# Attention on TensorE: batches of two units, values stationary in column halves, row sums from ScalarE

**Profile.** One profiled execution on the slowest core, in us unless ns is written; L12 is line 12 of the kernel. 1 busy time (PEld: TensorE's weight loads), 2 busy tenths in 40 slices (PEclk: granted clock), 3 DMA queues, 4 the chain that ended last, 5 costly groups with the idle time before them and its releaser, 6 DMA issues.

```text
span 507.1 us, 6940 instructions
## 1 busy us (share of the span) xinstructions
PE 487.4 (96%) x2616; PEld 417.1 (82%) x2616; DVE 181.4 (36%) x496; ACT 150.7 (30%) x302; POOL 116.6 (23%) x121
## 2 busy tenths in 40 slices
PE   4999999999999999999999999999859999999997
PEld 2888878888998888888888888888649998899995
DVE  5455555532642121241110511123794025405130
ACT  2566665532741010030010310023431212421121
POOL 6994222231424223140000400001463000500000
PEclk9999999999999999999999999999999999999999
DMA  8944444402431111100000000022000010010002
GB/s 324 317 158 162 168 163 176 145 3 62 131 120 63 60 45 41 41 1 0 1 1 1 0 0 0 0 83 93 2 0 0 21 42 1 21 43 0 2 21 105
DMA packets 13616, 33.16 MB, mean 65 GB/s; under 512 B 1552, under 2 KB 3088, under 8 KB 13584
## 3 DMA queue, kind: packets, MB, share of 16 engines
q1 hardware_dynamic: 13440, 31.96, 18.4%
q10 hardware_dynamic: 144, 0.79, 0.4%
HBM read 29.59 MB, written 3.15 MB: 65 GB/s over the span
## 4 chain that ended last, share of the span: by engine, by line
PE 92%; DVE 4%; ACT 2%; issue 1%; DMA 1%; DVEq 0%
PE ps L387 24%; PE ps L389 24%; PE ps L388 24%; PE ps L1095 8%; PE ps L1070 6%; PE ps L1060 6%; DVE wsp_l L382 1%; PE ps L1144 1%; DMA n_words<-in_n_both 1%; DVE stats L1002 1%; DVE V L1011 1%; ACT Vn_h L693 0%; DVE xsum L974 0%; DVE wo_h L377 0%; ACT V L678 0%
## 5 line engine op out<-in xcount | busy, mean ns | idle before, releaser
L986 DVE SCALAR_TENSOR_TENSOR R_l<-ps,R_h 128x512 fp32r<-128x512 f32 x36 | 24.9, 692 | 133.9 <-ACT R_h L665 133.9
L665 ACT ACTIVATE R_h<-ps 128x512 fp32r<-128x512 f32 x36 | 21.4, 596 | 132.6 <-PE ps L389 132.6
L389 PE MATMUL ps<-UT_h,wc_l 128*128 (+1 forms) x144 | 56.1, 390 | 0.0
L388 PE MATMUL ps<-UT_l,wc_h 128*128 (+1 forms) x144 | 56.1, 389 | 0.0
L387 PE MATMUL ps<-UT_h,wc_h 128*128 (+1 forms) x144 | 56.0, 389 | 0.0
L822 DVE CUSTOM_DVE_ANT_0 score<-ps,bias 128x256 f32<-128x256 f32 x96 | 36.9, 422 | 40.7 <-PE ps L1070 40.7
L1095 PE MATMUL ps<-vv,probT 128*128 128x65 f32 x384 | 48.2, 269 | 0.0
L571 POOL TENSOR_TENSOR UT_l<-xsum,UT_h 128x512 f32 (+1 forms) x12 | 16.1, 1349 | 137.5 <-ACT UT_h L656 137.5
L603 ACT ACTIVATE prob<-score,neg_max 128x256 f32<-128x256 f32 x96 | 43.0, 498 | 15.0 <-DVE neg_max L822 15.0
L1095 PEld LDWEIGHTS ps<-vv,probT 128*128 128x128 f32 x384 | 46.8, 193 | 0.0
L1070 PE MATMUL ps<-kk,qT 64*128 64x256 f32 x192 | 34.9, 444 | 6.5 <-DMA qT<-in_q_pairs 6.5
(11 more groups left out here) (128 smaller groups left out, 917.0 us busy)
## 6 DMA issues: line engine op xcount, KB each, us to landing
vv<-in_v_pairs SPq DMA_DIRECT2D x8, 780.0 KB, 4.4
kk<-in_k_pairs SPq DMA_DIRECT2D x7, 768.0 KB, 4.9
staged<-in_moe_w_ch SPq DMA_DIRECT2D x19, 256.0 KB, 3.5
qT<-in_q_pairs SPq DMA_DIRECT2D x8, 384.0 KB, 3.2
out<-out_sb SPq DMA_DIRECT2D x12, 256.0 KB, 2.0
staged<-in_moe_w_spatial SPq DMA_DIRECT2D x9, 256.0 KB, 2.7
staged<-in_moe_w_in SPq DMA_DIRECT2D x8, 256.0 KB, 2.7
staged<-in_moe_w_tok SPq DMA_DIRECT2D x6, 256.0 KB, 9.9
```

The source lines that it names most:

```text
L388: pe.matmul(o, a[0], b[1], start=False, stop=False, skip_group_check=True)
L389: return pe.matmul(o, a[1], b[0], start=False, stop=stop, skip_group_check=True)
L665: act.activation(R[0][:, f % 3, :], ps[:, 4 + f % 4, :], ACT.Relu).then_inc(ring_hi, 1)
L986: dve.scalar_tensor_tensor(out=R[1][:, f % 3, :], in0=ps[:, 4 + f % 4, :], scalar=0.0, in1=R[0][:, f % 3, :].bitcast(F32), op0=ALU.max, op ...
```

**Old kernel.**

| what | before |
|---|---|
| time, median of 3 runs | 588.33 us (588.16 to 591.17) |
| the profiled execution's own time | 508.95 us |
| its span | 507.1 us |
| granted TensorE clock, mean | 0.997 |
| busy: PE / PEld / DVE / ACT / POOL | 487.4 / 417.1 / 181.4 / 150.7 / 116.6 us |
| the chain that ended last | PE 92%, DVE 4%, ACT 2%, issue 1%, DMA 1% |

**Reference program.**

```python
scores = scale * np.matmul(q, k.transpose(0, 1, 3, 2))
rel = pos[:, None] - pos[None, :]
is_global = pos[None, :] < int(n_global)                 # 8
is_local = (rel >= 0) & (rel < int(n_local))             # 96
keep = is_global | is_local
dist = np.where(is_global & ~is_local, float(n_local), np.abs(rel))
scores = np.where(keep, scores + -slopes * dist, -1000000000.0)
a = np.exp(scores - max(scores)); a = a / (sum(a) + 1e-09)
x = np.matmul(a, v)                                      # [B, S, 512] after the heads are joined
u = x + (relu(x^T @ w_tok1) @ w_tok2)^T                  # then
x = u + relu(u @ w_ch1) @ w_ch2                          # and a gated block with a layer norm
```

**Change tried.** Two units of one pair are a batch, 24 in all. The values of one head (128 keys x 64) are now the stationary operand, with output in PSUM partitions 0 to 63 for one head and 64 to 127 for the other, and the turned probabilities stream. The result stands with the head size along the partitions, is copied to SBUF by ScalarE, and is turned back by TensorE. The row sums come from the exponential's accumulator on ScalarE, and VectorE inverts them once for a pair of heads. The first tile of each pair looks at 128 keys instead of 256. The probabilities are written over the scores. The first tiles of queries and keys are loaded by transfers of their own, and ScalarE makes a part of the bias of the first two heads.

```diff
+        def tile_keys(t):
+            return (0, 1) if t == 0 else (2 * t - 1, 2)
 # SyncE and ScalarE: first loads
-            sp.dma_start(qT[:, 0, :], qp[0, 0, :, :]).then_inc(qk_landed[0], 16)
+            sp.dma_start(qT[:, 0, 0:2 * P], qp[0, 0, :, 0:2 * P]).then_inc(qk_first, 16)
+            sp.dma_start(qT[:, 0, 2 * P:S], qp[0, 0, :, 2 * P:S]).then_inc(qk_landed[0], 16)
-            act.dma_start(kk[:, 0, :, :], kp[0, 0, :, :, :]).then_inc(qk_landed[0], 16)
+            act.dma_start(kk[:, 0, 0:3 * P], kp[0, 0, :, 0:3 * P]).then_inc(qk_first, 16)
+            act.dma_start(kk[:, 0, 3 * P:KB_PAIR * P], kp[0, 0, :, 3 * P:KB_PAIR * P]).then_inc(qk_landed[0], 16)
+            act.wait_ge(dist_ready, 1)
+            for h in range(2):
+                act.activation(bias[:, h, P:3 * P], dist[:, P:3 * P], ACT.Copy, scale=...).then_inc(bias_first, 1)
 # ScalarE
-                    act.activation(prob[:, u, h, :], score[:, u, h, :], ACT.Exp, bias=neg_max[:, u, h:h + 1],
-                                   scale=-1.0).then_inc(probs_ready, 1)
+                    p = prob[:, i % 2, u, h, 0:width]
+                    act.activation(p, p, ACT.Exp, bias=neg_max[:, i % 2, u, h:h + 1], scale=-1.0,
+                                   accum_out=den[:, n % 2, j, u, h:h + 1]).then_inc(probs_ready, 1)
+            def copy_out(i):
+                act.wait_ge(o_ready, i + 1)
+                wait(act, xt_ready, i - 1)
+                act.activation(oT[:, i % 2, :, :], ps[:, OT, 0:2 * P].rearrange("p (u k) -> p u k", u=2), ACT.Copy).then_inc(ot_copied, 1)
+                copy_probs(0)
+                for i in range(BATCHES):
+                    if i >= 1:
+                        copy_out(i - 1)
+                    if i + 2 < BATCHES:
+                        exps(i + 2, 0)
+                    if i + 1 < BATCHES:
+                        copy_probs(i + 1)
+                    if i + 2 < BATCHES:
+                        exps(i + 2, 1)
+                copy_out(BATCHES - 1)
 # VectorE
-                add_eps, invert: from the column of ones, once for three units
+            def invert(n):
+                dve.wait_ge(probs_ready, 4 * PB * (n + 1))
+                dve.tensor_scalar(recip[:, n % 2, :, :, :], den[:, n % 2, :, :, :], 1e-09, None, ALU.add)
...
+                dve.reciprocal(recip[:, n % 2, :, :, :], recip[:, n % 2, :, :, :]).then_inc(den_ready, 1)
+            def write_x(i):
+                dve.wait_ge(xt_ready, i + 1)
+                dve.tensor_tensor(X32[:, tile:tile + 2, hp * P:(hp + 1) * P]..., ps[:, XT, 0:2 * P]..., recip..., ALU.mult)
 # TensorE
-                for h in range(2):
-                    for blk in range(2):
-                        last = pe.matmul(ps[:, OB + g // GROUP % 2, o + h * (Dh + 1):o + (h + 1) * (Dh + 1)],
-                                         probT[:, g % 2, (2 * h + blk) * P:(2 * h + blk + 1) * P], vv[:, buf, t, blk, h, :],
-                                         start=blk == 0, stop=blk == 1)
+                for u in range(2):
+                    pe.wait_ge((pt_copied_act, pt_copied_dve)[u], i + 1)
+                    first, blocks = tile_keys(2 * j + u)
+                    o = u * P
+                    for blk in range(blocks):
+                        for h in range(2):
+                            last = pe.matmul(ps[Dh * h:Dh * (h + 1), OT, o:o + P], vv[:, buf, first + blk, h, :],
+                                             probT[:, i % 2, u, (2 * h + blk) * P:(2 * h + blk + 1) * P],
+                                             start=blk == 0, stop=blk == blocks - 1)
+            def turn_back(i):
+                pe.wait_ge(ot_copied, i + 1)
+                wait(pe, x_written, i)
+                for u in range(2):
+                    last = tr(ps[:, XT, u * P:(u + 1) * P], oT[:, i % 2, u, :])
+                last.then_inc(xt_ready, 1)
-                for g in range(UNITS):
-                    if g + 2 < UNITS:
-                        scores(g + 2)
-                    if g + 1 < UNITS:
-                        transpose_probs(g + 1)
-                    values(g)
+                for i in range(BATCHES):
+                    if i + 2 < BATCHES:
+                        scores(i + 2)
+                    if i + 1 < BATCHES:
+                        transpose_probs(i + 1)
+                    if i >= 1:
+                        turn_back(i - 1)
+                    values(i)
+                turn_back(BATCHES - 1)
```

More of the change, by code:

```diff
@@ L36, in build @@
     UNITS = PAIRS * NT
-    GROUP = 3
-    GROUPS = UNITS // GROUP
+    PB = NT // 2
+    BATCHES = PAIRS * PB
+    KB_PAIR = 2 * NT - 1
     GK = 32
@@ L42, in build @@
     NEG = -1000000000.0
-    assert B == 2 and Dh == 64 and D == CH and FG == CH and NT == 6 and TB == 2 and NT % 2 == 0 and NT % GROUP == 0
+    assert B == 2 and Dh == 64 and D == CH and FG == CH and NT == 6 and TB == 2 and NT % 2 == 0 and PB == 3
     ctx = ExitStack()
@@ L128, in build @@
         qT = ar("qT", [P, 2, S], F32)
[L129 to L136, removed]
+        kk = ar("kk", [P, 2, KB_PAIR * P], F32)
+        vv = ar("vv", [P, 2, KB_PAIR, 2, Dh], F32)
+        prob = ar("prob", [P, 2, 2, 2, 2 * P], F32)
+        at_pt = at_b + 48 * KB
+        ar = region(at_pt)
+        probT = ar("probT", [P, 2, 2, 4 * P], F32)
+        oT = ar("oT", [P, 2, 2, P], F32)
+        dist = ar("dist", [P, 3 * P], F32)
+        scratch = region(at_pt)
         rel_i = scratch("rel_i", [P, 2 * P], I32)
@@ L182, in build @@
         bias_ready = sem("bias_ready")
+        bias_first = sem("bias_first")
+        qk_first = sem("qk_first")
         pe_passed = sem("pe_passed")
@@ L192, in build @@
         o_ready = sem("o_ready")
+        ot_copied = sem("ot_copied")
+        xt_ready = sem("xt_ready")
         den_ready = sem("den_ready")
@@ L389, in three, with place @@
             return pe.matmul(o, a[1], b[0], start=False, stop=stop, skip_group_check=True)
[L391 to L405, removed]
+        def place(i):
+            n, j = divmod(i, PB)
+            return n, n % 2, j, n // HP, n % HP
+        def tile_keys(t):
+            return (0, 1) if t == 0 else (2 * t - 1, 2)
         X2_LAST = [2, 3, 0, 1]
@@ L465, in _ @@
                                              .rearrange("a c d p -> (a c d) p")).then_inc(a_landed, 16)
[L466 to L473, removed]
+                                k_all = kp[bass.ds(b, 1), bass.ds(hp, 1), rows, :].rearrange("a c d k -> (a c d) k")
+                                sp.dma_start(a_kT[:, 0:P], k_all[:, 0:P]).then_inc(a_landed, 16)
+                                sp.dma_start(a_kT[:, P:S].rearrange("d (t p) -> d t p", p=P),
+                                             k_all[:, P:KB_PAIR * P].rearrange("d (t w) -> d t w", w=2 * P)[:, :, 0:P])\
+                                    .then_inc(a_landed, 16)
+                                v_all = vp[bass.ds(b, 1), bass.ds(hp, 1), :, :, h, :].rearrange("a c p t d -> (a c p) t d")
+                                sp.dma_start(a_v[:, 0:1, :], v_all[:, 0:1, :]).then_inc(a_landed, 16)
+                                sp.dma_start(a_v[:, 1:NT, :], v_all[:, 1:KB_PAIR:2, :]).then_inc(a_landed, 16)
             for s in range(EARLY_END, WSP):
@@ L541, in _ @@
                 first_pieces()
-                for G in range(GROUPS):
+                for G in range(BATCHES):
                     pool.wait_ge(x_written, G + 1)
-                    split_group(G)
+                    split_batch(G)
             with pool.Else():
-                pool.wait_ge(probs_ready, 4)
+                pool.wait_ge(probs_ready, 8)
                 for buf in range(2):
@@ new lines, in _, with exps @@
+            for h in range(2):
+                act.activation(bias[:, h, P:3 * P], dist[:, P:3 * P], ACT.Copy, scale=-(2.0 ** (-8.0 * (h + 1) / H)) / SCALE)\
+                   .then_inc(bias_first, 1)
+            def exps(i, u):
+                n, buf, j, b, hp = place(i)
+                width = P * tile_keys(2 * j + u)[1]
+                if j == 0 and u == 0:
+                    wait(act, den_ready, 2 * (n - 1))
+                for h in range(2):
+                    act.wait_ge(scores_read, 4 * i + 2 * u + h + 1)
+                    p = prob[:, i % 2, u, h, 0:width]
+                    act.activation(p, p, ACT.Exp, bias=neg_max[:, i % 2, u, h:h + 1], scale=-1.0,
+                                   accum_out=den[:, n % 2, j, u, h:h + 1]).then_inc(probs_ready, 1)
@@ new lines, in copy_probs @@
+            def copy_probs(i):
+                n, buf, j, b, hp = place(i)
+                act.wait_ge(pt_ready, 2 * i + 1)
+                wait(act, o_ready, i - 1)
+                width = P * tile_keys(2 * j)[1]
+                act.activation(probT[:, i % 2, 0, :].rearrange("p (h k) -> p h k", h=2)[:, :, 0:width],
+                               ps[:, PT, :].rearrange("p (h k) -> p h k", h=2)[:, :, 0:width], ACT.Copy)\
+                   .then_inc(pt_copied_act, 1)
```

(190 more changed lines are left out.)

83 lines of the change are left out of this document (24 added, 59 removed).

**After the run.** Faster: a run takes 4.5% less time than it did.

| what | before | after |
|---|---|---|
| time, median | 588.22 us (lowest of 10: 508.57) | 485.89 us (484.46 to 486.36, 10 runs) |
| ratio of the undisturbed runs, 95% interval | | 0.9546 (0.9524 to 0.9568) |
| span of the profiled execution | 507.1 us | 482.2 us |
| granted TensorE clock, mean | 0.997 | 0.993 |

The change is worth 4.5%, about 23 us; between the two profiled executions it is 24.9 us.

What follows compares the result with a forecast made beforehand. TensorE was taken to bound attention: 24 batches fall from about 99 to 78 us, 21 less; 1 us is given back for ScalarE and about 1 us gained at the start, giving 567 us, likely 559 to 581.

Steps and rivals of the forecast that it cites:

- Column halves overlap: Value matmuls in attention: two heads in different column halves overlap like score row halves; 0.96 us a batch instead of 1.68.
- strongest rival: Attention: column halves do not overlap, ScalarE and longer copies hold the batch, 0.3 us stalls; about 592 us; slower had 0.05.
- that chain: Score and value passes: only the first head's second pass runs beside the second head's first; 16 value passes cost 9 slots.
- weight loads of 128 columns: Old value matmuls: held by their weight loads, 8 of them in 0.97 us for 1.00 us of matmuls.
- Transposes: TensorE transposes in attention: stay at 1.18 us a batch.
- gave back 1 us for it: ScalarE in attention: with row sums at 0.15 each it needs 3.4 us a batch, so 1 us of gain is returned.
- The half-width tile: First tile of each pair of heads in attention: takes about 0.65 us off in one batch of three.
- the turning back: Value results on TensorE: two more transposes per batch, about 0.25 us.
- The start: Before the first scores, with their 6.52 us wait for keys and VectorE's bias until 8.5 us: about 1 us shorter.

**Why the prediction was right, and where its terms missed.**

**The main cause.** The kernel got faster by about 23 us (508.6 to 485.9 us, ratio 0.9546) because TensorE, which alone holds attention, needs 3.11 us instead of 4.12 for two units of work. Times 24 batches that is 24.2 us. Per full batch the chain of waits gives, before and after: scores 1.26 and 1.06, transposes 1.18 and 1.02, values 1.68 and 1.02, turning back 0 and 0.22; the half-width first tile takes 0.21 off each of three stages once in three batches. Worked out from these rows, the swap of operands nets 0.66 - 0.22 = 0.44 us a batch (10.6 us in all), joining two units in a stage 0.20 + 0.16 = 0.36 us (8.6 us), and half tiles 0.21 us (5.1 us). The first was tested: with the streamed form of the values put back alone the batch took 3.53 us, 0.42 more, and the kernel 492.6 us, 6.7 more. So of the 23 us about 7 come from the swap and 16 stay without it. Joining and half tiles are told apart only by the rows; neither was undone by itself, nor was the start, the other way to the row sums or the scores that are now overwritten.

**Column halves overlap.** The prediction took this over from the scores, where the two heads run side by side in the upper and lower half of the array. It is right, and the chip showed it: in a kernel whose value matmuls go head 0, 0, 1, 1, sending both heads to the same column half took the value stage from 1.08 to 1.89 us and the kernel from 486.5 to 502.2 us. The Trainium skill, "TensorE: Matmul & The Clock Gate", Part 3 (packing small matmuls), says that matmuls in different column tiles run at the same time, and gives 2.38 times the pace for three tiles. This trace agrees for two halves: 16 passes of 0.108 us (a pass is one of the two instructions of a float32 matmul) take 1.02 us, where one half alone takes 1.89. The prediction's strongest rival had no overlap and 592 us, slower than before by 0.3 us of stalls a batch; without the overlap the kernel took 502.2 us, still 6 us less than the 508.6 before, so that price was too high.

**How they overlap was wrong.** The prediction took only the first head's second pass to run beside the second head's first, so that 4 passes fill three slots of 0.21 us, and 16 value passes nine. That hangs on program order, and program order hardly matters: with the heads ordered 0, 0, 1, 1 the value stage took 1.08 us where that chain asks for 1.45, and the same edit to the scores gave 1.07 against 1.49. The rows fit another sum: all passes two at a time (8 pairs of 0.108 = 0.86 us), and about 0.16 us of passage from one stage to the next (for scores 4 pairs of 0.21 and about 0.2). The trace of the kernel before shows the pairs already. In the window 96.10 to 96.44 us TensorE has started two of the four score passes; the other two start after 96.44 us:

```profile
96.13 0.49 PE L1070 MATMUL ps<-kk,qT 64*128 64x256 f32 x2
```

The right total of 0.63 us for 4 passes hid the wrong picture: for the eight value matmuls of a batch 0.96 us were forecast and 1.02 measured, for its four score matmuls 1.07 and 1.06. So the error did not show in the time, and that is luck.

**Why the old form was slow.** The prediction said that weight loads of 128 columns held it. The traces fit that and do not prove it. With 128 stationary columns a pass costs 0.110 us for 64 streamed columns ((1.73 - 1.29) / 4) and 0.112 us for 128 streamed columns (499.9 us with that form in the new kernel). So the old form paid for 128 streamed columns and used 64. That is what the swap takes back: with the same number of passes, each streams twice the columns and has a partner in the other half. A weight load of the old form took 193 ns in the trace, one with 64 stationary columns 137. That the load sets the 0.11 us, and not another floor of a pass, was not tested by itself.

**Transposes were the largest mis-sized term.** They were said to stay at 1.18 us a batch. They fell to 1.02: eight transposes in a row pay the passage between stages once, not twice. The prediction let the scores and values gain from the joining and not the transposes. Over 24 batches it is 3.8 us, and with it the forecast of 21 us for attention would have been nearly the 24.2 measured. The half-width tile was right (0.64 us measured, about 0.65 forecast), the turning back nearly (0.22 for 0.25).

**ScalarE does not hold the batch.** The prediction put ScalarE at 3.4 us a batch, near what TensorE needs, and gave back 1 us for it. ScalarE is busy for 2.68 us of a batch of 3.12 (32.18 of 37.40 us). Two terms were too large: exponentials without sums start 0.40 us apart, not 0.44 (the prediction halved 0.89 us, which holds one start and one whole exponential of 0.50), and a sum adds 0.09 us, not 0.15, for which there was no row. With the sums taken out attention ended at the same point (85.97 against 85.92 us) and the kernel took 485.6 us against 485.9.

**The start came 1.3 us earlier**, for 1 forecast: first scores at 4.93 instead of 6.52 us, first transposes at 8.26 instead of 9.60. The prediction called the first wait one for keys; the row names the transfer of the queries. What the smaller first transfers, the bias on ScalarE and the half-width first tile each gave was not tested.

**What was gained and not kept.** Steady state and start make 25.5 us, but the first dense matmul comes 23.3 us earlier (85.83 instead of 109.17). Waits that the prediction did not have are enough to account for it: 1.49 us for the keys of the third pair, whose transfer was asked for at 14.22 us, took 9.71 us, and which TensorE, now faster, would have needed at 22.48; 0.73 us for the first copies of probabilities, before 11.23 us; and at the end of attention 0.20 us for such a copy and twice 0.48 us for the new copies to SBUF, which no other work hides there. That is 3.4 us, against one wait of 0.33 us in the kernel before over the same stretch; it is 1 us more than is missing, so the rows do not balance exactly. With the values streamed as before, the wait for keys was 0.17 us and the three at the end were gone.

**The rest of the profile's gain** lies behind attention. From the first dense matmul to the first product with the spatial weights both kernels take the same (109.17 to 378.1, 85.83 to 354.8), and from there to the end the new one takes 1.6 us less. The windows around that point (busy time of PE, PEld, DVE, ACT and POOL, then the granted clock, where 1.00 is 2.4 GHz) show where. Before:

```profile
374.00:377.00 3.00, 1.22 (x8) 0.90 (x6) 2.96 (x6) 1.73 (x4) 1.82 (x3) 1.00 0.00 0
377.00:380.00 3.00, 1.86 (x6) 1.90 (x7) 2.93 (x5) 1.01 (x2) 3.00 (x2) 0.68 0.00 0
380.00:384.00 4.00, 4.00 (x21) 4.00 (x20) 1.50 (x3) 0.63 (x1) 4.00 (x4) 0.81 0.00 0
```

After:

```profile
347.70:350.70 3.00, 1.19 (x4) 1.19 (x5) 2.06 (x7) 1.59 (x4) 2.03 (x2) 0.83 0.00 0
350.70:353.70 3.00, 2.73 (x10) 2.38 (x8) 2.96 (x6) 1.73 (x4) 1.82 (x3) 0.60 0.00 0
353.70:356.70 3.00, 1.90 (x11) 1.93 (x12) 2.93 (x5) 1.01 (x2) 3.00 (x2) 1.00 0.00 0
356.70:360.70 4.00, 4.00 (x25) 4.00 (x24) 2.52 (x3) 1.14 (x2) 4.00 (x4) 1.00 0.00 0
```

TensorE had been partly idle in both (busy for 1.22 of 3 us, and for 1.19 of 3), and in both the granted clock falls between its 2.4 GHz level and 1.2. Before, it is still low from 380 to 384 us where TensorE is busy throughout (21 matmuls in 4 us). After, it falls earlier, and the same 4 us hold 25. The run without row sums, whose attention ends within 0.15 us of the new kernel's, keeps the low clock longer:

```profile
353.80:356.80 3.00, 1.90 (x7) 1.92 (x7) 2.93 (x5) 1.01 (x2) 3.00 (x2) 0.50 0.00 0
356.80:360.80 4.00, 4.00 (x20) 4.00 (x19) 1.29 (x3) 0.63 (x1) 4.00 (x4) 0.76 0.00 0
```

From the first product with the spatial weights to the end the kernel before takes 129.0 us, the new one 127.4 and the profiles of six variants of the new kernel 128.8 to 130.2, whatever the length of their attention. So the 1.6 us belong to this one execution (484.0 us, below all ten timed runs) and should not be credited to the change. Why the low clock falls where it does stays open.

**The range.** The forecast was 567 of 588.33 us, a ratio of 0.964; 0.9546 measured lies inside its range (0.950 to 0.988). The gain was 4.5% where 3.6% was said. A part of the difference is the base: 21 us were forecast and about 23 measured, and 21 us of 508.6 would be 4.2%. The rest is the transposes, less the waits that were not foreseen; these two errors of 3 to 4 us offset each other in large part, which is luck.

**What to carry to other kernels.**

Where a float32 matmul streams few columns against a 128-column stationary operand, look at its pace per pass (a float32 matmul is two): if it does not fall with the streamed width, swap the operands and put two independent products in different halves of the array. Send them to different halves above all; their program order is of little account. Count the passage between kinds of TensorE work as a term of its own for every stage, transposes too, and where TensorE gets faster look again at when each transfer was asked for.

**What the runs showed of the hardware that was not expected.**

- Matmuls of different halves overlap even if the program issues four passes to one half and then four to the other: 1.08 us for 16 passes in that order, 1.02 with the heads alternating, 1.89 when all go to one half.
- A change of the kind of work on TensorE costs a part of each stage that does not grow with its passes: 16 and 12 value passes take 1.02 and 0.81 us, 0.053 a pass, which leaves about 0.17 us for the stage.
- The accumulator output of an exponential adds a read of 0.19 us to ScalarE's timeline, but the read overlaps, and the next exponential starts after 0.49 us instead of 0.40.
